# Folding every expert's gate product ahead, in the convolution stage

## What was changed

The transposed down weights are loaded in the convolution stage, into two buffers of their own, one expert for every two steps. TensorE makes half an expert's fold in each step, after the logits, and ScalarE and VectorE put its high and low part into a table of all 8 experts in SBUF. In the first mixture GpSimd copies an expert's columns from the table behind its down weights, and the folds, their loads and their waits are gone from its units. In the convolution's step TensorE's transposes now come ahead of the ranks, ScalarE takes the exponentials ahead of reading the convolution, and VectorE splits the transposed rows ahead of the places.

```diff
--- before.py
+++ after.py
...
@@ -127,6 +125,8 @@
         xt = sb("xt", [P, 3 * UNIT], F32R)
         hid_hi = sb("hid_hi", [P, FT, UNIT], F32R)
         hid_lo = sb("hid_lo", [P, FT, UNIT], F32R)
+        w2_turned = [sb(f"w2_turned{i}", [P, 2, F]) for i in range(2)]
+        w_fold = sb("w_fold", [P, E, FT, 2, E], F32R)
         kept = sb("kept", [P, SUBS, ROW])
         rows1 = sb("rows1", [P, SUBS, ROW])
         sent = sb("sent", [P, SUBS, ROW])
...
@@ -183,28 +184,43 @@
             engine.tensor_tensor(lo, src, hi.bitcast(F32), ALU.subtract).then_inc(done, 1)
-        def load_turned(sp, e):
+        def load_turned(sp, e, half):
+
+            if not (isinstance(e, int) and e < 2):
+                sp.wait_ge(fold_ready, e - 1)
+                passed(sp)
             src = w2_t[bass.ds(e, 1), :, :] if not isinstance(e, int) else w2_t[e:e + 1, :, :]
-            sp.dma_start(w2_turned[:, 0, :], src[0, 0:DA, :]).then_inc(turned_loaded, 16)
-            sp.dma_start(w2_turned[0:DB, 1, :], src[0, DA:D, :]).then_inc(turned_loaded, 16)
-
-        def fold(pe, bank, f):
-
-            o, c = bank[:, f * E:(f + 1) * E], slice(f * P, (f + 1) * P)
-            nc.tensor.matmul(o, w2_turned[:, 0, c], gates[:, 0, 1 + E:NL], start=True, stop=False)
-            mm = nc.tensor.matmul(o, w2_turned[0:DB, 1, c], gates[0:DB, 1, 1 + E:NL], start=False, stop=True)
-            if f == FT - 1:
+            sp.dma_start(w2_turned[half][:, 0, :], src[0, 0:DA, :]).then_inc(turned_loaded[half], 16)
+            sp.dma_start(w2_turned[half][0:DB, 1, :], src[0, DA:D, :]).then_inc(turned_loaded[half], 16)
+
+        def fold(pe, bank, e, half, part):
+
+            if part == 0:
+                pe.wait_ge(turned_loaded[half], (e // 2 + 1) * 32 if isinstance(e, int) else (e - half) * 16 + 32)
+            for f in range(part * FT // 2, (part + 1) * FT // 2):
+                o, c = bank[:, f * E:(f + 1) * E], slice(f * P, (f + 1) * P)
+                nc.tensor.matmul(o, w2_turned[half][:, 0, c], gates[:, 0, 1 + E:NL], start=True, stop=False)
+                mm = nc.tensor.matmul(o, w2_turned[half][0:DB, 1, c], gates[0:DB, 1, 1 + E:NL], start=False, stop=True)
+            if part == 1:
                 mm.then_inc(fold_ready, 1)
-        def fold_hi(act, bank, slot, nth):
-            act.wait_ge(fold_ready, nth)
-            nc.scalar.activation(w_dn[:, slot, :, 0, D:D + E], bank[:, 0:FT * E].rearrange("p (f j) -> p f j", j=E),
-                                 ACT.Copy).then_inc(fold_hi_done, 1)
-
-        def fold_lo(dve, bank, slot, nth):
-            dve.wait_ge(fold_hi_done, nth)
-            nc.vector.tensor_tensor(w_dn[:, slot, :, 1, D:D + E], bank[:, 0:FT * E].rearrange("p (f j) -> p f j", j=E),
-                                    w_dn[:, slot, :, 0, D:D + E].bitcast(F32), ALU.subtract).then_inc(fold_lo_done, 1)
+        def folded(e, lo):
+            at = slice(e, e + 1) if isinstance(e, int) else bass.ds(e, 1)
+            return w_fold[:, at, :, lo, :].rearrange("p o f j -> p (o f) j")
+
+        def fold_hi(act, bank, e):
+            act.wait_ge(fold_ready, e + 1)
+            nc.scalar.activation(folded(e, 0), bank[:, 0:FT * E].rearrange("p (f j) -> p f j", j=E), ACT.Copy).then_inc(fold_hi_done, 1)
+
+        def fold_lo(dve, bank, e):
+            dve.wait_ge(fold_hi_done, e + 1)
+            nc.vector.tensor_tensor(folded(e, 1), bank[:, 0:FT * E].rearrange("p (f j) -> p f j", j=E), folded(e, 0).bitcast(F32),
+                                    ALU.subtract).then_inc(fold_lo_done, 1)
+
+        def put_fold(pool, slot, e):
+            at = slice(e, e + 1) if isinstance(e, int) else bass.ds(e, 1)
+            nc.gpsimd.tensor_copy(w_dn[:, slot, :, :, D:D + E], w_fold[:, at, :, :, :].rearrange("p o f h j -> p (o f) h j").bitcast(F32))\
+              .then_inc(fold_put, 1)
         def load_weights(sp, n):
@@ -315,6 +331,12 @@
             dist_done, exp_done, pick_done = sem("dist_done"), sem("exp_done"), sem("pick_done")
             rank_done, dest_done = sem("rank_done"), sem("dest_done")
             scattered = [sem(f"scattered{i}") for i in range(4)]
+            p_fold = p_rank[:, 256:256 + FT * E]
+
+            def folding(i, b, k):
+                h = i - 1
+                e = h // 2 if isinstance(i, int) else b * 2 + (k - 1) // 2
+                return e, ((k - 1) // 2) % 2, (k + 1) % 2
             def steps(eng, step):
@@ -334,6 +356,8 @@
                         if not (isinstance(i, int) and i < 2):
                             sp.wait_ge(conv_ready, (i - 1) * 4)
                             passed(sp)
+                        if k % 2 == 0 and not (isinstance(i, int) and i == 0):
+                            load_turned(sp, i // 2 if isinstance(i, int) else b * 2 + k // 2, (k // 2) % 2)
                         at = i * GROUP
                         src = x_flat[bass.ds(at, GROUP), :] if not isinstance(i, int) else x_flat[at:at + GROUP, :]
                         sp.dma_start(x_in[0:TP, k % 2, :, :], src.rearrange("(t p) d -> p t d", p=TP)).then_inc(x_loaded[k % 2], 16)
@@ -360,14 +384,13 @@
                             sp.dma_start(gates[half * DB:(half + 1) * DB, 1, at:at + E], w[DA:D, :]).then_inc(s_gates, 16)
                     load(1, 0, 1)
                     sp.wait_ge(band_loaded, 32)
+                    load_turned(sp, 0, 0)
                     load_weights(sp, 0)
                     load(2, 0, 2)
                     load(3, 0, 3)
                     with sp.Fori(1, B) as b:
                         for k in range(GB):
                             load(b * GB + k, b, k)
-                    sp.wait_ge(conv_ready, NG * 4)
-                    load_turned(sp, 0)
                     write_tails(sp, 0, range(0, E, 2), tails_sp[0])
                 @block.gpsimd
@@ -432,6 +455,8 @@
                                                     bounds_check=CL * CAP - 1, oob_is_err=False).then_inc(scattered[k], 16)
                     steps(pool, scatter)
+                    pool.wait_ge(fold_lo_done, 1)
+                    put_fold(pool, 0, 0)
                     for k in range(GB):
                         pool.wait_ge(scattered[k], 16 * TG * B)
@@ -482,6 +507,8 @@
                     def ranks(i, b, k):
                         pe.wait_ge(pick_done, i + 1)
+                        if k % 2 == 1 and not (isinstance(i, int) and i < 1):
+                            pe.wait_ge(fold_lo_done, i // 2 + 1 if isinstance(i, int) else b * 2 + (1 if k == 1 else 0))
                         mm = nc.tensor.matmul(p_rank[:, 0:(TG + 1) * CL], before[0:TP, :], pick[0:TP, :], start=True, stop=False)
                         for s in range(1, TG + 1):
                             mm = nc.tensor.matmul(p_rank[:, s * CL:(TG + 1) * CL], ones[0:TP, :], pick[0:TP, 0:(TG + 1 - s) * CL],
@@ -503,27 +530,29 @@
                     def step(i, b, k):
                         static = isinstance(i, int)
                         conv(i, b, k, 0)
-                        if not static or i >= 2:
-                            ranks(i - 2, b, (k - 2) % GB)
                         if not static or i >= 1:
                             transpose(i - 1, b, (k - 1) % GB, 0)
                             transpose(i - 1, b, (k - 1) % GB, 1)
                         conv(i, b, k, 1)
+                        if not static or i >= 2:
+                            ranks(i - 2, b, (k - 2) % GB)
                         if not static or i >= 1:
                             logits(i - 1, b, (k - 1) % GB)
+                            if not static or i >= 2:
+                                pe.wait_ge(dest_done, i - 1)
+                            e, half, part = folding(i, b, k)
+                            fold(pe, p_fold, e, half, part)
                         conv(i, b, k, 2)
                         conv(i, b, k, 3)
                     steps(pe, step)
-                    ranks(NG - 2, B - 1, GB - 2)
                     transpose(NG - 1, B - 1, GB - 1, 0)
                     transpose(NG - 1, B - 1, GB - 1, 1)
+                    ranks(NG - 2, B - 1, GB - 2)
                     logits(NG - 1, B - 1, GB - 1)
+                    pe.wait_ge(dest_done, NG - 1)
+                    fold(pe, p_fold, E - 1, 1, 1)
                     ranks(NG - 1, B - 1, GB - 1)
-                    pe.wait_ge(conv_read, NG * 4)
-                    pe.wait_ge(turned_loaded, 32)
-                    for f in range(FT):
-                        fold(pe, p_conv[:, 0, :], f)
                 @block.scalar
                 def _(act):
@@ -575,10 +604,11 @@
                         if not static or i >= 1:
                             hi_xt(i - 1, b, (k - 1) % GB, 0)
                             hi_xt(i - 1, b, (k - 1) % GB, 1)
+                            exps(i - 1, b, (k - 1) % GB)
                         for v in range(4):
                             read_conv(i, b, k, v)
-                        if not static or i >= 1:
```

(48 more changed lines are left out.)

## What the kernel has to compute

```python
out = np.einsum('hk,bskhg->bshg', softmax(weight), x_unf)      # convolution, 7 taps, 8 heads
x = out.reshape(B * S, D)
# first mixture
do_compute = x @ w_skip > 0
xc = x[do_compute]
e_idx = np.argmax(xc @ w_gate, axis=1)
gate_w = softmax(xc @ w_gate)[np.arange(len(xc)), e_idx]
y[mask] = gate_w[mask, None] * (np.maximum(xc[mask] @ w1[e], 0.0) @ w2[e])   # for each expert e
out[do_compute] = xc + y
# second mixture: all rows
logits = x @ w_gate2 + modality_bias[modality_id]
out[mask] = gate_w[mask, None] * (np.maximum(x[mask] @ w1[e], 0.0) @ w2[e])  # for each expert e
```

## The kernel as it stood

| | before |
|---|---|
| time, median of 3 runs | 1280.58 us (1277.03 to 1288.77) |
| the profiled execution's own time | 1285.19 us |
| its span in the profile | 1283.5 us |
| TensorE busy (its matmuls) | 1167.3 us, 91% |
| VectorE / GpSimd / ScalarE busy | 638.7 / 462.2 / 451.2 us |
| mean granted clock of TensorE | 0.906 of full speed |

### Its profile

How to read it: one execution, slowest core, us unless ns; L and a number is a source line. 1 busy time by engine, 2 the same in 40 slices (tenths; PEclk the granted TensorE clock), 3 DMA queues, 4 the chain that set the end, 5 groups by cost and what they waited for, 6 DMA issues and landing times. The chain is left out here.

```text
span 1283.5 us, 27275 instructions
## 1 busy us (share of the span) xinstructions
PE 1167.3 (91%) x8549; PEld 1141.3 (89%) x8550; DVE 638.7 (50%) x1896; ACT 451.2 (35%) x847; POOL 462.2 (36%) x576
## 2 busy tenths in 40 slices
PE   6688878749999999999992999999999999999997
PEld 6688777649999999989992999999999999999997
DVE  3455555614566655656664444443444444444444
ACT  2223223123444434434441433333333333333333
POOL 3645554623333243233242332323233323332234
PEclk9766666557999999999996999999999999999999
DMA  5334333354424244243313411111111111111111
GB/s 143 91 100 111 96 101 91 110 142 115 121 70 122 58 131 117 63 122 102 85 52 99 122 45 40 41 41 38 44 39 43 38 44 38 44 38 44 38 41 30
DMA packets 85580, 97.91 MB, mean 76 GB/s; under 512 B 26738, under 2 KB 76230, under 8 KB 85554
## 3 DMA queue, kind: packets, MB, share of 16 engines
q1 hardware_dynamic: 68362, 67.04, 20.2%
q0 software_dynamic: 15072, 28.47, 6.6%
q10 hardware_dynamic: 2120, 2.09, 0.5%
HBM read 65.79 MB, written 33.54 MB: 77 GB/s over the span
## 5 line engine op out<-in xcount | busy, mean ns | idle before, releaser
L884 PE MATMUL p_h<-xt,w_up 128*128 128x256 f32 x3600 | 462.4, 286 | 15.8 <-ACT xt L956 9.8
L884 PEld LDWEIGHTS p_h<-xt,w_up 128*128 128x128 f32 x3600 | 449.6, 191 | 20.8 <-ACT xt L956 11.9
L897 PE MATMUL p_y<-w_dn,hid_hi 128*128 128x384 f32 (+1 forms) x1440 | 446.9, 371 | 0.0
L977 ACT ACTIVATE hid_hi<-p_h 128x512 fp32r<-128x512 f32 x360 | 214.6, 599 | 516.4 <-PE p_h L884 469.9
L1075 DVE SCALAR_TENSOR_TENSOR hid_lo<-p_h,hid_hi 128x512 fp32r<-128x512 f32 x360 | 246.8, 691 | 214.0 <-ACT hid_hi L977 178.0
L893 PE MATMUL p_y<-w_dn,hid_lo 128*128 128x192 f32 (+1 forms) x1440 | 352.3, 255 | 0.0
L893 PEld LDWEIGHTS p_y<-w_dn,hid_lo 128*128 128x128 f32 x1440 | 276.0, 192 | 0.0
L897 PEld LDWEIGHTS p_y<-w_dn,hid_hi 128*128 128x128 f32 x1440 | 272.4, 189 | 0.8
L831 POOL DMA_INDIRECT out<-y_out,idx x114 | 112.3, 985 | 243.1 <-DVE y_out L1068 222.6
L824 POOL TENSOR_TENSOR split<-ahead,split 128x256 fp32r<-128x256 f32 x94 | 64.3, 684 | 307.4 <-ACT split L960 307.3
L430 POOL DMA_INDIRECT buckets<-rows,idx x128 | 122.7, 959 | 98.7 <-DVE idx L691 61.9
(11 more groups left out here) (190 smaller groups left out, 1231.0 us busy)
## 6 DMA issues: line engine op xcount, KB each, us to landing
ahead<-buckets SPq DMA_DIRECT2D x94, 202.0 KB
x_in<-in_x SPq DMA_DIRECT2D x16, 672.0 KB
stage<-in_w SPq DMA_DIRECT2D x11, 768.0 KB
kept<-buckets SPq DMA_DIRECT2D x33, 202.0 KB, 2.4
stage<-in_w SPq DMA_DIRECT2D x11, 512.0 KB
stage<-in_w SPq DMA_DIRECT2D x22, 256.0 KB
x_in<-in_w_t SPq DMA_DIRECT2D x9, 512.0 KB
x_in<-in_w_t SPq DMA_DIRECT2D x9, 256.0 KB
```

The costliest lines, as they stand in the source:

```text
L884: mm = nc.tensor.matmul(o, w_up[:, slot, w, f * P:(f + 1) * P], xt[:, a * UNIT:(a + 1) * UNIT], start=(m == 0), stop=(m == len(terms) - 1))
L897: mm = nc.tensor.matmul(p_y[:, t, 0:2 * COLS], hid_hi[:, f, c], w_dn[:, slot, f, :, 0:COLS], start=(f == 0), stop=(f == FT - 1))
L977: nc.scalar.activation(hid_hi[:, 2 * b:2 * b + 2, :], p_h[:, b % HB, :].rearrange("p (f c) -> p f c", f=2), ACT.Relu).then_inc(hi_done, 1)
```

## Timing with the edit

New time over old: 1.0113, so slower.

The changed kernel takes 1296.86 us (median of 10 runs, 1285.80 to 1300.92), against 1280.10 us for the kernel before in the same comparison. The ratio is 1.0113, 95% interval 1.0079 to 1.0148: slower by about 1.1%, where the forecast was faster by 1.8%.

A forecast was written before the change was run, and what follows sets the result against it. TensorE was taken to bound both stretches the change touches. From 1280.6 us, minus 41 for folds, minus 3 at the change of stage, plus 25 of convolution stage gave about 1261, or 1240 with a raised clock; predicted 1258, range 1228 to 1297.

The forecast's parts named there:

- What was taken out: First mixture: removing the folds, seven blocks at 30 us, the first 8.4, and its 2.4 us weight wait, saves 41 us.
- What the folds cost in TensorE's time: Convolution stage: 64 added fold pieces cost 34 us at full clock, 67 at half, some 55 at a clock of 0.6.
- What was to be filled or won back: Convolution stage: 25 to 35 us of waits and half-clock time filled or won back, so it grows only about 25 us.
- the two waits that the prediction named: TensorE in the convolution stage: 18.2 us for the transposed rows' lower halves, 8.6 us before the next convolution.
- while ScalarE reads the convolution late: Convolution stage: folds run on TensorE during ScalarE's late reads, part of the 25 to 35 us credit.
- the ranks, put between the transposes and the logits: Convolution stage: this order gives TensorE work while the halves are split, part of the 25 to 35 us credit.
- That fewer gaps might raise the clock: If fewer gaps raise TensorE's clock as well, the whole kernel takes 1240 us instead of about 1261.
- The change of stage, forecast 3 us shorter: Between convolution stage and first mixture: removing the fold at the stage's end saves perhaps 3 us.
- The way to the other side: Convolution stage: clock stays half, folds fill little, stage grows 67 us, whole about 1302 us; slower by over 1%: chance 0.17.

## Looking back

### Why the prediction was wrong

**The main cause.** Moving the folds wins nothing, and the step order that came with it loses about 10 us. With the folds moved and each engine's order of work left as it was (the old order), the convolution stage grew by 37.2 us, the first mixture shrank by 41.4, and the kernel took 1.0034 times the time before (1.0004 to 1.0064). The new order takes that to 1.0113 (1.0079 to 1.0148). Between the two profiled spans these are 10.0 us, with 7.2 of the stage and 3.8 of the change of stage as the main parts. The stage's 7 us go with ScalarE's part of the order: with the exponentials alone put back behind the reads of the convolution, the stage fell from 276.3 to 269.3 us, against 269.1 in the old order.

**What was taken out, forecast 41 us: right in size, in part by luck.** The first mixture shrank by 42.1 us. The forecast was about 38 us for eight experts' folds and 2.4 for a wait. TensorE's busy time fell by 47.9 us, and 11.7 us of a new wait came in, for VectorE's choice of expert in each expert's first unit, which the folds had covered. That busy time fell by some 10 us more than the folds' price fits a faster beginning of the mixture: from 8 to 26 us after its first up matmul the granted clock was 0.50, the half level, before the change, and 1.00 after it (74 and 126 matmuls). It was so in all eight kernels profiled: 0.50 to 0.54 in the three with the folds in the mixture, 0.91 to 1.00 in the five with the folds moved. Why is not settled, and the prediction had neither term.

**What the folds cost in TensorE's time, forecast 55 us: right.** The busy time of the stage rose by 51.4 us, 0.80 us for each of 64 pieces, between 0.53 at full clock and 1.05 at the half level. A second set of 64 pieces, computed into the same place, cost 53.1 us more.

**What was to be filled or won back, forecast 25 to 35 us: this is the step that failed.** TensorE's idle time in the stage fell by 7.0 us, from 42.7 to 35.7, and the mean clock gave nothing (0.66 and 0.67). So the stage grew by 44.4 us where 25 had been put down, and these 19 us are the whole gain of the forecast's sum (41 + 3 - 25). No row carried the credit: the two waits that the prediction named held 26.8 us together. With the folds moved and the old order kept the idle time fell by 16.4 us, to 26.3; the new order gave 9.4 of them back, where the prediction counted its moves as help, in two ways.

The first was that the folds run "while ScalarE reads the convolution late", without asking why it reads late. It reads late because the exponentials, which wait for distances and so for the logits, now stand in ScalarE's queue ahead of the read that frees the bank for the third convolution. In a kernel with the new order and no fold moved, that made TensorE wait 2.7 us a step: it idled 74.7 us, 32 more than before, and the stage was 25 us longer. With the exponentials alone put back the stage was 21 us shorter, 14 of them idle time and 7 busy time, at a higher clock (0.74 in place of 0.68). The kernel before had no such queue on ScalarE, so filling that wait brings nothing over it.

The second was that the ranks, put between the transposes and the logits, give TensorE work while the halves are split. But the waits ahead of the logits, 22.0 us before, came to 55.9 us with the moves on TensorE and VectorE alone and no fold moved, and with the folds moved to 26.8 us in the new order against 8.7 in the old. So these moves are not shown to be free, and which of the two makes that wait was not taken apart.

Idle time here is a recorded figure with modelled ends: in a step of the kernel before VectorE began to read the logits at 145.4 us, though the last of their matmuls is recorded as done at 143.9. The lengths of the stage are firmer than their split into busy and idle time.

**That fewer gaps might raise the clock: not borne out in the stage.** The prediction gave it 21 us (1240 in place of 1261) without a working. The mean granted clock of the stage was 0.66 before, 0.67 after, and 0.65 with the folds computed twice, while TensorE's recorded busy time went from 82% to 87% and 96% of the stage; the highest, 0.74, came in a kernel that was recorded busy for 74%. The Trainium skill's page "TensorE: Matmul & The Clock Gate", Part 1, section "What's actually happening", has the throttled clock as the default, which activity releases. Here a nearly unbroken row of small matmuls and weight loads did not give the stage a higher mean clock.

**The change of stage, forecast 3 us shorter: it grew by 4.9.** The fold at the stage's end was not what the next stage waited for: without it, in the old order, the change of stage took 27.8 us, against 26.7 before. In the changed kernel the last two groups of GpSimd's scatters run into each other, and VectorE's tables, made at the same time, took 18.5 us in place of 6.7. SyncE's first read of a table followed 3.4 us after they were done, 10.4 before, so 7 of these 11.8 us were absorbed and the rest is the 4.9. The slow tables stay with the exponentials put back (18.5 us) and go with the whole old order (6.8), so they come with TensorE's or VectorE's moves, though not from these alone: with each fold piece computed twice GpSimd paused again and the tables took 6.8 us. That slow tables and scatters without a pause go together holds in eight profiles; holding back ScalarE's tail writes left the tables at 15.1 us. Why VectorE pauses there is not settled. The Trainium skill's page "SBUF — State Buffer", section "SBUF: two separate sides", has a port pair that VectorE and GpSimd lock against each other, which could have a part in it; no run here took it apart.

**The way to the other side.** The prediction's way to a slower time was a clock at its half level and folds that fill little, with 67 us more stage (about 1304 us by its own terms, given as 1302). The folds did fill little in net; the clock was the mean that it had been, and the price per piece was the forecast one. That the time came near that end is luck: what it lacked was a cost of the order itself.

**The rest.** 2.9 us lie behind the first mixture, where the two kernels do the same work. That part took 599.5 to 600.3 us in the three kernels with the folds in the mixture and 601.1 to 602.4 in the five with the folds moved; no run here explains it.

### What to carry to other kernels

Before crediting work with filling a wait, ask whether the wait is in the kernel before or is made by the same change; run the order and the moved work apart, as two kernels that each do half. In an engine's queue, an instruction that waits for a late result must not stand ahead of one that frees a buffer for the engine that bounds the stage. Work moved from a stage at full clock to one at a mean of two thirds costs there half as much again (0.80 us a piece here against 0.53), and pays only as far as real idle time is there to take it.

### What the runs showed of the hardware

VectorE's instructions on one partition and at most 80 numbers, which take 0.13 to 0.27 us each, were held up by 1.8 to 3.1 us at a time while GpSimd issued sixteen indirect DMAs without a break, and hardly at all while it issued eight after a pause (tables 18.5 against 6.7 us). The cause is open.

A convolution stage in which TensorE's recorded busy time went from 82% to 96% by small matmuls with a weight load each kept its mean granted clock (0.66 and 0.65). The stretch from 8 to 26 us into the first mixture ran at 0.50 to 0.54 in three kernels with folds among its matmuls and at 0.91 to 1.00 in five without them.
